# The first half block of attention in another order, weights loaded in place, and products of the identity on TensorE between its steps

**Profiler page.** The page is one execution under the profiler, slowest core; times in us unless marked ns, Lnnn a source line. Parts: engine busy times, 40 slices in busy tenths (PEclk is TensorE's granted clock), DMA queues, the critical chain, the costliest instruction groups (busy, mean ns, idle before and its releaser), DMA issues.

```text
span 1044.5 us, 19077 instructions
## 1 busy us (share of the span) xinstructions
PE 996.7 (95%) x7125; PEld 944.5 (90%) x7125; DVE 547.5 (52%) x980; ACT 393.3 (38%) x883; POOL 102.4 (10%) x122
## 2 busy tenths in 40 slices
PE   3598999999999999999999999999999999999998
PEld 2487999999899999999999999999999999999997
DVE  4768877576685766857746545223233233143211
ACT  2344444444444445444455534222222232132111
POOL 5223411000110002200001121000000000000000
PEclk9778999999999999999999999999999999999999
DMA  8033432101320113201122431100100100100000
GB/s 216 9 105 101 115 86 47 42 19 42 88 47 16 44 42 83 47 17 47 48 84 72 132 103 41 61 1 1 61 0 0 60 0 0 60 0 0 31 1 31
DMA packets 98800, 52.19 MB, mean 50 GB/s; under 512 B 60564, under 2 KB 92840, under 8 KB 98728
## 3 DMA queue, kind: packets, MB, share of 16 engines
q1 hardware_dynamic: 93952, 49.99, 17.1%
q10 hardware_dynamic: 4776, 1.19, 0.5%
HBM read 41.72 MB, written 9.44 MB: 49 GB/s over the span
## 4 chain that ended last, share of the span: by engine, by line
PE 89%; DVE 7%; issue 2%; ACT 1%; ACTq 1%; DVEq 0%
PE banks L1139 29%; PE banks L1070 18%; PE banks L1056 17%; PE banks L1154 14%; PE banks L1010 2%; PE banks L1037 2%; PE banks L1021 2%; PE banks L999 1%; PE banks L1025 1%; DVE pos L858 1%; PE banks L1042 1%; PE banks L1013 1%; DVE sm L805 1%; DVE g1lo L865 1%; DVE sm L817 0%
## 5 line engine op out<-in xcount | busy, mean ns | idle before, releaser
L899 DVE TENSOR_TENSOR g<-banks,silu 128x384 f32<-128x384 f32 x72 | 40.1, 557 | 238.2 <-ACT silu L701 238.2
L1139 PE MATMUL banks<-xnhi,W_back 128*128 128x384 f32 x528 | 141.8, 338 | 0.0
L1139 PE MATMUL banks<-xnhi,W_front 128*128 128x384 f32 x528 | 138.4, 335 | 0.0
L701 ACT ACTIVATE silu<-banks 128x384 f32<-128x384 f32 x72 | 35.4, 492 | 260.8 <-PE banks L1139 260.8
L1070 PE MATMUL banks<-g1hi,W_front 128*128 128x288 f32 x512 | 118.1, 306 | 0.0
L1056 PE MATMUL banks<-xhi,W_front 128*128 128x288 f32 x512 | 117.4, 308 | 0.0
L858 DVE SCALAR_TENSOR_TENSOR pos<-neg,coef,pos 128x288 f32<-128x288 f32 x128 | 73.1, 571 | 82.3 <-ACT neg L664 80.9
L1070 PE MATMUL banks<-g1hi,W_back 128*128 128x288 f32 x512 | 113.6, 302 | 0.5 <-DVE g1lo L865 0.5
L1056 PE MATMUL banks<-xhi,W_back 128*128 128x288 f32 x512 | 113.0, 298 | 0.0
L663 ACT ACTIVATE pos<-banks 128x288 f32<-128x288 f32 x128 | 52.2, 408 | 154.5 <-PE banks L1056 154.3
L1139 PEld LDWEIGHTS banks<-xnhi,W_back 128*128 128x128 f32 x528 | 95.9, 188 | 1.8
(11 more groups left out here) (148 smaller groups left out, 1930.5 us busy)
## 6 DMA issues: line engine op xcount, KB each, us to landing
stage<-in_moe_w_out_dram SPq DMA_DIRECT2D x26, 256.0 KB, 3.0
x_scratch<-xbuf SPq DMA_DIRECT2D x8, 576.0 KB, 3.3
xn<-x_scratch SPq DMA_DIRECT2D x6, 768.0 KB, 4.7
out_dram<-ysb SPq DMA_DIRECT2D x18, 256.0 KB, 2.1
vwin<-in_v_dram SPq DMA_DIRECT2D x90, 51.0 KB
q_tok<-in_q_dram SPq DMA_DIRECT2D x58, 72.0 KB, 2.0
v<-in_v_dram SPq DMA_DIRECT2D x26, 144.0 KB
stage<-in_moe_w_in_dram SPq DMA_DIRECT2D x14, 256.0 KB, 2.8
```

The costliest lines, as they stand in the source:

```text
L701: act.activation(silu[:, c % 2, :], gate_b[c % 2][:, 0:TB2], ACT.Silu).then_inc(s_silu, 1)
L899: dve.tensor_tensor(g2[:, c % 2, :], val_b[c % 2][:, 0:TB2], silu[:, c % 2, :], ALU.mult).then_inc(s_g2, 1)
L1139: last = pe.matmul(bank[:, 0:TB2], w, x[:, t, :], start=(t + j == 0), stop=(t == KT - 1 and j == 2))
```

**Old kernel.**

| | before |
|---|---|
| median of 3 runs | 1045.68 us (1041.91 to 1047.33) |
| the profiled execution, its own time | 1046.33 us |
| its span in the trace | 1044.5 us |
| PE busy | 996.7 us (95%) |
| PE weight loads (PEld) busy | 944.5 us (90%) |
| DVE (VectorE) busy | 547.5 us (52%) |
| ACT (ScalarE) busy | 393.3 us (38%) |
| POOL (GpSimd) busy | 102.4 us (10%) |
| mean granted TensorE clock | 0.984 |

**Task.**

```python
# q, k, v: (4, 8, 576, 64) float32, factor = 4, scale = 1/sqrt(64)
q_d = q.reshape(B, H, S // 4, 4, D).mean(axis=3)      # the same for k_d, v_d
out_d = sm_attn(q_d, k_d, v_d)                        # softmax attention on 144 positions
out_up = np.repeat(out_d, 4, axis=2)
mask = np.abs(pos[:, None] - pos[None, :]) < 4
scores = np.where(mask, scale * q @ k.T, -1e9)
attn = exp(scores - max) / (sum + 1e-9)
x = (out_up + attn @ v)                               # to (2304, 512)
# first MLP, 512 -> 2048 -> 512
h = x @ w_in
x = (np.maximum(h, 0) + alpha * np.minimum(h, 0)) @ w_out
# second MLP, 512 -> 1536 -> 512
xn = x / sqrt(mean(x * x) + 1e-6) * rms_g
return (silu(xn @ w_gate) * (xn @ w_val)) @ w_out2
```

**Change tried.**

- The front's steps get an order of their own on each of TensorE, ScalarE and VectorE (W n is n products of the 128x128 identity with itself into a bank that nobody reads; H and L split a weight piece, X splits a tile of xbuf). There are 60 such products in all, and fewer banks (6) for the front's steps.
- In the front the subtraction of the maximum is the bias of the exponential, and the sums come from its accumulator, so that P is 2 and E is 6 instructions on ScalarE; VectorE has a small scaling of the maximum instead of two subtractions and two sums.
- A first Exp of one column runs before the first copy on ScalarE.
- Weight pieces are loaded where their low part will lie, with no staging ring. Up to 16 loads are under way; pieces 0 to 19 are asked for during the front, and 20 to 31 wait for its end. Pieces of the second MLP wait for the last use of what they overwrite.
- All rounding of weights is ScalarE's; GpSimd only subtracts for the odd pieces, all of them after the front (three of the odd pieces were split during the front before). ScalarE rounds up to two pieces for each chunk of the first half block (one before).
- The second MLP's splitting begins at chunk 3 of the last half block instead of 1.

```diff
+    W_FRONT, LOADS = 20, 16
+    EARLY = (0, 2, 4)
+    SPLIT_IN_CHUNK = [[n for n in (2 * c + 1, 2 * c + 6) if n < Q1] for c in range(C1)]
+    HI_ORDER = list(EARLY) + [n for chunk in SPLIT_IN_CHUNK for n in chunk] + list(range(Q1, Q1 + Q2))
-    FIRST_STEPS = ("A0 B0 A1 P0 E0 B1 A2 F0 P1 E1 C0 B2 A3 F1 D0 P2 E2 C1 B3 F2 D1 P3 E3 C2 F3 D2 C3 D3")
+    FIRST_PE = ("W12 A0 W2 A1 W3 K0 B0 W2 A2 W3 B1 A3 W6 B2 W3 C0 W2 B3 W4 D0 W4 C1 W3 D1 W4 C2 W4 D2 W4 C3 W4 D3")
+    FIRST_ACT = ("A0 A1 K0 A2 P0 E0 A3 P1 E1 C0 H0 P2 E2 D0 C1 X0 H2 P3 E3 D1 C2 X1 H4 D2 C3 X2 D3 X3")
+    FIRST_DVE = "A0 A1 B0 A2 B1 F0 A3 B2 F1 B3 D0 F2 X0 L0 F3 D1 L2 X1 D2 L4 X2 D3 X3"
-    PIECES_AFTER = {("F", 1): (0, 1), ("F", 2): (2, 3), ("F", 3): (4, 5)}
-
-    PIECE0, PER_CHUNK1, PER_CHUNK2 = 1, 1, 2.2
+    PIECE0, PER_CHUNK1, PER_CHUNK2 = 3, 1, 2.2
...
+        loaded = ExitStack()
+        W_raw = sb("W_raw", [P, Q1, 2, PIECE], f32, loaded)
+        loaded.close()
         W_front = sb("W_front", [P, W_FRONT, 2, PIECE], f32r)
...
         def wait_piece(eng, n):
 
-            i, _ = ring_slot(n)
-            eng.wait_ge(s_stage_in[i], 16 * (1 if n < RING_FIRST else (n - RING_FIRST) // RING + 2))
+            eng.wait_ge(s_w_in[n % LOADS], 16 * (n // LOADS + 1))
+
+        def wait_hi(eng, n):
+
+            eng.wait_ge(s_whi, HI_ORDER.index(n) + 1)
 
         def wpiece(i, part):
...
             return before
 
-        first_order = [(w[0], int(w[1:]), j) for w in FIRST_STEPS.split() for j in range(parts_of(0, w[0]))]
-        first_bank_of = in_banks(first_order, [4, 5, 6, 7, 0, 1, 2, 3])
+        def first_order(text):
+            return [(w[0], int(w[1:]), j) for w in text.split() for j in range(parts_of(0, w[0]))]
+
...
-                i, dst = ring_slot(n)
+                i = n if n < Q1 else n - Q1
+                if n >= LOADS:
+                    wait_piece(sp, n - LOADS)
                 if n < Q1:
                     c, src = n // 2, (w_in, w_leaky)[n % 2]
+                    if n == W_FRONT:
+                        drained(sp, 0, 0, "D", G - 1)
                 else:
-                    c, src = (n - Q1) // 3, (w_gate, w_val, w_out)[(n - Q1) % 3]
+                    c, src = i // 3, (w_gate, w_val, w_out)[i % 3]
+
+                    if i < Q1:
+                        sp.wait_ge((s_h, s_g_used)[i % 2], C1 * (NB1 - 1) + i // 2 + 1 + BEGUN)
+                    else:
+                        drained(sp, B - 1, 1, "D", G - 1)
+                dst = wraw(i)
                 if src is w_leaky or src is w_out:
                     src = src[c * P:(c + 1) * P, :]
                 else:
                     dst = dst.rearrange("p (t f) -> p t f", t=KT)
                     src = src.rearrange("(t p) f -> p t f", p=P)[:, :, c * P:(c + 1) * P]
-                sp.dma_start(dst, src).then_inc(s_stage_in[i], 16)
+                sp.dma_start(dst, src).then_inc(s_w_in[n % LOADS], 16)
...
             load_v(0, 0, 1)
             load_q(0, 0, 3)
             load_piece(0)
-            load_piece(1)
             load_v4(0, 2)
             load_v(0, 0, 2)
             load_piece(2)
-            load_piece(3)
             load_v4(0, 3)
             load_v(0, 0, 3)
-            for n in range(4, RING_FIRST):
-                load_piece(n)
+            load_piece(4)
+            for n in range(W_FRONT):
+                if n not in EARLY:
+                    load_piece(n)
             load_q(0, 1, 0)
             load_v(0, 1, 0)
             load_v(0, 1, 1)
-            for n in range(RING_FIRST, EARLY + RING):
-                load_piece(n)
 
...
                 i = n if n < Q1 else n - Q1
-                if rounded_by_pool(n):
-                    wait_piece(pool, n)
-                    pool.tensor_copy(wpiece(i, 0), ring_slot(n)[1]).then_inc(s_whi_pool, 1)
-                    pool.wait_ge(s_whi_pool, rounded(n, True))
-                else:
-                    pool.wait_ge(s_whi, rounded(n, False))
-                pool.tensor_tensor(wpiece(i, 1), ring_slot(n)[1], wpiece(i, 0).bitcast(f32), ALU.subtract
+                wait_hi(pool, n)
+                pool.tensor_tensor(wpiece(i, 1), wraw(i), wpiece(i, 0).bitcast(f32), ALU.subtract
                                    ).then_inc(s_wlo[1], 1)
 
...
             for p in range(G):
                 v_sums(0, p)
-                if p > 0:
-                    piece_lo(2 * p - 1)
             pool.memset(ones[:, :], 1.0).then_inc(s_consts, 1)
-            pool.memset(eps6[:, :], 1.0e-6).then_inc(s_consts, 1)
             mask_half(1)
-            for n in range(EARLY + 1, Q1, 2):
-                wait_back(pool, n)
+            for n in range(1, Q1, 2):
                 piece_lo(n)
...
-                    if i < Q1:
-                        act.wait_ge((s_h, s_g_used)[i % 2], C1 * (NB1 - 1) + i // 2 + 1 + BEGUN)
-                    elif i == Q1:
-                        drained(act, B - 1, 1, "D", G - 1)
-                act.activation(wpiece(i, 0), ring_slot(n)[1], ACT.Copy).then_inc(s_whi, 1)
+                act.activation(wpiece(i, 0), wraw(i), ACT.Copy).then_inc(s_whi, 1)
+
+            def first_softmax(kind, p):
+                sm, buf = probs_of(0, 0, p)
+                if kind == "P":
+                    act.wait_ge(s_dmax, p + 1)
+                    for e in range(2):
+                        last = act.activation(sm[:, e, LOCAL:SCORES], sm[:, e, LOCAL:SCORES], ACT.Exp,
+                                              bias=negmaxd[:, buf, e:e + 1], scale=1.0 / FACTOR ** 2,
+                                              accum_out=sums[:, buf, e, WH:WH + 1])
+                    last.then_inc(s_expd, 1)
+                if kind == "E":
+                    act.wait_ge(s_max, p + 1)
+                    for e in range(2):
+                        for w in range(WH):
+                            own = sm[:, e, w * KW:(w + 1) * KW]
+                            last = act.activation(own, own, ACT.Exp, bias=negmax[:, buf, e, w:w + 1],
+                                                  accum_out=sums[:, buf, e, w:w + 1])
+                    last.then_inc(s_exp, 1)
 
             def attention(b, h, kind, p, j):
...
 
+            def split_pair(b, half, t):
+                drained(act, b, half, "D", t)
...
                     chunk_hi(b, half, c)
-                    if pieces and 2 * c + EARLY < Q1:
-                        wait_back(act, 2 * c + EARLY)
-                        piece_hi(2 * c + EARLY)
+                    if pieces:
+                        for n in SPLIT_IN_CHUNK[c]:
+                            piece_hi(n)
...
-                if (kind, p) == ("B", 0):
+
+            act.wait_ge(s_eps, 1)
+            act.activation(eps_out[:, :], eps6[:, :], ACT.Exp).then_inc(s_eps, 1)
+            for kind, p, j in first_order(FIRST_ACT):
+                if kind == "K":
                     coefficients()
-                for n in PIECES_AFTER.get((kind, p), ()):
-                    if n % 2 == 0:
-                        piece_hi(n)
-            split_x(0, 0)
+                elif kind == "H":
+                    piece_hi(p)
+                elif kind == "X":
+                    split_pair(0, 0, p)
+                elif kind in "PE":
+                    first_softmax(kind, p)
+                else:
+                    attention(0, 0, kind, p, j)
...
         def _(dve):
             def piece_lo(n):
-                dve.wait_ge(s_whi, rounded(n, False))
+                wait_hi(dve, n)
                 i = n if n < Q1 else n - Q1
-                dve.tensor_tensor(wpiece(i, 1), ring_slot(n)[1], wpiece(i, 0).bitcast(f32), ALU.subtract
+                dve.tensor_tensor(wpiece(i, 1), wraw(i), wpiece(i, 0).bitcast(f32), ALU.subtract
                                   ).then_inc(s_wlo[0], 1)
+
+            def normalise(n, sums, local, down):
+                dve.tensor_scalar(sums, sums, 1.0e-9, None, ALU.add).then_inc(s_guard, 1)
+                dve.wait_ge(s_guard, n + 1)
+                dve.reciprocal(rsum[:, :, :], sums).then_inc(s_rsum, 1)
+                dve.wait_ge(s_rsum, n + 1)
+                dve.tensor_tensor(local, local,
+                                  rsum[:, :, 0:WH].unsqueeze(3).to_broadcast([QW, 2, WH, KW]), ALU.mult
+                                  ).then_inc(s_prob, 1)
+                dve.tensor_tensor(down, down, rsum[:, :, WH:WH + 1].to_broadcast([QW, 2, SD]), ALU.mult
+                                  ).then_inc(s_prob, 1)
+
+            def first_softmax(kind, p):
+                sm, buf = probs_of(0, 0, p)
+                local = sm[:, :, 0:LOCAL].rearrange("p e (w k) -> p e w k", k=KW)
+                down = sm[:, :, LOCAL:SCORES]
+                if kind == "B":
+                    dve.wait_ge(s_consts, 1 + WH)
+                    filled(dve, 0, 0, kind, p)
+                    dve.tensor_tensor(sm[:, :, 0:SCORES], bank_pair(0, 0, kind, p)[0:QW, :, 0:SCORES],
```

(158 more changed lines are left out.)

10 lines of the change are left out of this document (1 added, 9 removed).

**Effect.** The kernel now needs 1.6% less time.

The changed kernel takes 1027.93 us (median of 4 runs, 1026.28 to 1029.15), the kernel before 1044.18 us: a ratio of 0.9841, with a 95% interval of 0.9809 to 0.9874. The profiled execution took 1029.15 us, its span is 1027.4 us (1044.5 us before) and its mean granted clock 0.996 (0.984). PE was busy for 998.2 us, DVE 538.2, ACT 407.1, POOL 89.9.

What follows compares the result with a forecast made beforehand. TensorE was taken to set the time once the first MLP runs, leaving gains in the front and the low clock after it. 12.5 + 2.2 - 2 = 12.7 us, so 1033 us, range 1024 to 1041.

Steps and rivals of the forecast that it cites:

- a front 12.5 us shorter: Before the first MLP: the last tile of x split at about 46.5 us, 12.5 us earlier, from steps placed.
- close gaps: In the front: new orders close gaps where one engine waited for a step queued too late; no size of its own.
- 11 us of work off VectorE: In the front's softmax: two subtractions and two sums fewer, 2.7 us a pair of heads, 11 us for four.
- The clock should be full: 2.2 us more: First two chunks of the first MLP: identity products between the front's steps keep the clock full, gaining 2.2 us.
- The 2 us that I took off for the first half block: First half block: VectorE may wait for ScalarE, which rounds two pieces per chunk; 2 us lost, less GpSimd's smaller share.
- I had put each at 0.2 us: In the front: the 60 identity products take about 0.2 us each, mostly in waits; 1 us of delay counted.
- the case that the change is slower: ScalarE's second piece and late loads of pieces 20 to 31 delay 14 chunks over 1 us each: 1052 us; slower, chance 0.04.

**Why the prediction was right, and where its steps were not.**

- **The right cause was forecast, a shorter front, and its size was short by 7 us.** The front is the attention of the first half block, which runs alone ahead of the first MLP. I forecast 1033 us from a front 12.5 us shorter; the kernel took 1027.93 us with a front 19.5 us shorter (last tile of the MLP's input split at 40.60 us, 60.11 us before). Undoing the parts one after the other gives: without the products of the identity 1029.74 us, with the subtractions and sums of the softmax back on VectorE as well 1036.54 us, with the old step orders as well 1045.22 us (kernel before: 1044 us). So in this sequence the new orders are worth 8.7 us, the new softmax 6.8 us, the products 1.8 us; all else in the change costs about 1 us. The orders are the largest part, and in my sum they had no figure of their own: "close gaps" stood inside steps placed by hand. What they close is seen in VectorE's idle time between 10 us and the end of the front, 16.3 us with the old orders and 5.8 us with the new ones at the same work. With the old ones TensorE's score step of the next pair of heads stood behind the turning of probabilities, which waits for VectorE, so VectorE stood for 3.62 and 2.65 us until both were through. The worth of a part depends on what else is there: the softmax alone, taken back from the changed kernel, is 4.9 us, and the orders were taken back only with the other two.
- **The softmax was sized well.** I took 11 us of work off VectorE and put 1.5 us a pair of heads on ScalarE. Measured: 8.6 us off VectorE, 1.8 us a pair more on ScalarE (3.0 us against 1.17 us). Without the products the front became 6.6 us shorter by it; with the orders alone VectorE had set its pace, busy for 9.9 of 10 us from 20 to 30 us and for 9.8 from 30 to 40 us.
- **The speed of TensorE inside the front was left out of the sum.** I counted the clock only for the first two chunks of the first MLP and took the front's steps as slow as before. With the products the median record of the local score products takes 247 ns, without them 373 ns, and the front is 3.2 us shorter for it. The profile's row of the granted clock shows 1.00 in both cases, which is why I overlooked it.
- **"The clock should be full: 2.2 us more" failed.** It took for granted that TensorE goes from the front straight into the first MLP. It stood for 4.34 us for the q of the next half block, whose load was issued at 36.79 us behind 20 weight pieces. By 43.37 us its clock was at the lower level again: the products of 288 columns took 0.44 us up to 46.6 us, and 0.29 us from then on. The first 24 products took 5.0 us (43.37 to 48.33 us) where they had taken 5.9 us (59.15 to 65.02 us), so 0.9 us were gained and not 2.2 us. With that one load moved ahead of 17 pieces the first MLP began at 40.12 us, ran at full speed from its first product on, and the kernel took 1025.58 us.
- **The 2 us that I took off for the first half block are about what was lost, but the reason is not shown.** I took them off because ScalarE rounds two weight pieces per chunk, so that VectorE may wait for it. From its first product to its store the first half block took 79.7 us before and 80.2 us after. TensorE was busy 1.3 us less, at a mean clock of 0.96 and not 0.92, and idle 1.7 us more (7.8 against 6.0 us). VectorE did wait for ScalarE's rounding, nine times and 5.2 us in all, and not once before. But its whole idle time is nearly the same, 17.7 and 17.5 us, and no run gives ScalarE one piece per chunk again. The load that held TensorE up at the start of this half block was the small one of q.
- **What the products are worth hangs on that load.** As the change has it, they are 1.8 us by the medians (the intervals overlap); with q early, 1025.58 against 1029.48 us without them, 3.9 us; with the softmax back on VectorE, where nothing waits for q, 1032.79 against 1036.54 us, 3.75 us. I had put each at 0.2 us; at full clock each costs TensorE 0.25 us (four between 30.14 and 31.14 us), and the first twelve took 4.45 us. The front is shorter all the same.
- For the case that the change is slower I gave 1052 us. It cannot be added up from what I gave for it: 1 us in each of 14 chunks on top of the 1045.68 us of the kernel before would be about 1060 us.
- The page "TensorE: Matmul & The Clock Gate" of the Trainium skill, section "Part 1: The HAM clock gate", says that the throttled state is the default one and that activity releases it. The traces agree: score products of 373 ns without and 247 ns with the products between the steps, and slow ones again after a stand of 4.34 us. The same part warns that the clock's trace events can be unreliable; here too the measurement of the instructions decides, not the row of the clock.

The range, 1024 to 1041 us, held, and 1025.58 us without the wait for q would lie in it too. That the forecast of 1033 us was off by only 5 us is in part luck: the front gained 7 us more than I had placed, and 3.7 us of that were lost again, since the first MLP began only 15.8 us earlier, while the clock gave 0.9 us and not 2.2 us.

**What to carry to other kernels.**

Where engines with fixed programs pass work in a ring, look for a step that is ready but stands behind one that waits: an engine that is idle while it has the most work (here VectorE, 3.62 us and 2.65 us at a time) is the sign. Here putting the ready steps first gave more (8.7 us) than taking work away (6.8 us). When a stage is made shorter, go through the transfers that the next one needs and issue the small, early ones ahead of the bulk. Work that only keeps TensorE's clock up pays in full only if nothing makes TensorE stand between it and the products that should profit: here 1.8 us with such a stand and 3.9 us without.

**What the runs showed of the hardware that I had not expected.**

- The granted clock of the profile is not the speed of the products at the start of a run. It reads 1.00 from 10 to 30 us in the kernel before, where the twelve records of one pair's local score products took 1.33 us (at 10.83 us); with the identity products twelve took 0.77 us (at 12.15 us), also at 1.00. At 40.71 us of the kernel before, where the row reads 0.67, twelve took 1.33 us as well. At the start of a run, compare the same product's duration between kernels, not the row.
- An exponential with an accumulator output is two records on ScalarE, the activation and a read of 0.18 to 0.21 us that overlaps it. Eight of them (six of 102 columns, two of 144) took 3.0 us, so 0.37 us each on average.
- The load of q (the second of its two transfers of 72 KB) took 5.76 us to land behind the weight pieces, where the median over the whole kernel is 1.9 us. The DMA queue moved 335 GB/s in that stretch (30 to 40 us).
